# Moving the low-part subtraction of the MLP's hidden activation from VectorE to GpSimd

### What does this kernel compute?

```python
h = x @ w_in                        # 3072 x 384 by 384 x 2048
g = h * np.clip(h + 3.0, 0.0, 6.0) / 6.0
x2 = g @ w_out                      # 3072 x 2048 by 2048 x 384
...
out = (((x2 @ w1) * (x2 @ w2)) @ w3) @ w_out2
```

### Which lines change?

The subtraction that makes gL leaves VectorE's program and is put into GpSimd's, for slice n in the slot of slice n, ahead of a weight split in the same slot. The waits and semaphores stay the same: it waits for the cast of its slice and for the buffer of gL, and g_sb of slice n waits for gL of slice n-1, since both read the one g_sb.

```diff
@@ VectorE @@
-            def low_g(n):
-                dve.wait_ge(s["hswish_high"], n + 1)
-                if n >= 3:
-                    dve.wait_ge(s["mlp1_step"], n - 2)
-                dve.tensor_tensor(gL[:, (n % 3) * UNIT:(n % 3 + 1) * UNIT], g_sb[:, :],
-                                  gH[:, (n % 3) * UNIT:(n % 3 + 1) * UNIT].bitcast(F32),
-                                  ALU.subtract).then_inc(s["hswish_low"], 1)
...
                     if n is not None:
-                        if n >= 1:
-                            low_g(n - 1)
                         dve.wait_ge(s["relu_done"], n + 1)
                         if n >= 1:
                             dve.wait_ge(s["hswish_low"], n)
...
-            low_g(FT1 * NU - 1)
@@ GpSimd @@
+            def low_g(n):
+                pool.wait_ge(s["hswish_high"], n + 1)
+                if n >= 3:
+                    pool.wait_ge(s["mlp1_step"], n - 2)
+                pool.tensor_tensor(gL[:, (n % 3) * UNIT:(n % 3 + 1) * UNIT], g_sb[:, :],
+                                   gH[:, (n % 3) * UNIT:(n % 3 + 1) * UNIT].bitcast(F32),
+                                   ALU.subtract).then_inc(s["hswish_low"], 1)
+
             for u in units:
                 for sl in range(FT1):
+                    n = mlp_n(u, sl)
+                    if n is not None:
+                        low_g(n)
                     for i in SPLIT_W.get((u, sl), ()):
                         split_L(pool, i)
```

### What did one profiled run look like?

The page is one execution under the profiler, slowest core; times in us unless marked ns, Lnnn a source line. Parts: engine busy times, 40 slices in busy tenths (PEclk is TensorE's granted clock), DMA queues, the critical chain, the costliest instruction groups (busy, mean ns, idle before and its releaser), DMA issues.

```text
span 975.6 us, 14750 instructions
## 1 busy us (share of the span) xinstructions
PE 891.4 (91%) x5721; PEld 815.8 (84%) x5721; DVE 517.0 (53%) x797; ACT 431.6 (44%) x653; POOL 100.1 (10%) x72
## 2 busy tenths in 40 slices
PE   6954788889999898999898999999999999999996
PEld 3544687878999898999898999998888888888886
DVE  6639769769778678688687643463111111111110
ACT  5553654664575666565556322553122222222121
POOL 1012232000000000000000000001222221213121
PEclk9977799999999999999999999999999999999999
DMA  9694332353443532632731521601001010102001
GB/s 353 217 256 122 90 57 73 111 97 103 113 94 99 126 94 75 140 82 74 163 86 46 115 59 32 253 1 57 1 29 37 19 48 4 61 1 65 1 33 35
DMA packets 64473, 85.86 MB, mean 88 GB/s; under 512 B 6928, under 2 KB 50576, under 8 KB 64400
## 3 DMA queue, kind: packets, MB, share of 16 engines
q1 hardware_dynamic: 64400, 84.87, 31.5%
HBM read 45.22 MB, written 11.01 MB: 58 GB/s over the span
## 4 chain that ended last, share of the span: by engine, by line
PE 48%; DVE 19%; ACT 10%; issue 8%; SPq 8%; DMA 5%; DVEq 0%; ACTq 0%
PE hb L950 10%; PE acc L972 8%; PE hb L809 6%; PE bQ L950 5%; PE bR L950 5%; PE acc L829 5%; DMA F<-QKs 5%; PE bP L972 3%; SPq L349 2%; DVE g_sb L1272 2%; DVE gL L1225 2%; PE acc L903 2%; ACT t_sb L1058 2%; PE bQ L859 2%; DVE x_sb L1163 2%
## 5 line engine op out<-in xcount | busy, mean ns | idle before, releaser
L809 PE MATMUL hb<-xHL,winH 128*128 128x384 f32 x768 | 163.7, 348 | 10.9 <-DMA xHL<-yHL 7.6
L829 PE MATMUL acc<-gH,woutH 128*128 128x384 f32 x384 | 130.8, 341 | 18.5 <-DVE gL L1225 15.2
L809 PEld LDWEIGHTS hb<-xHL,winH 128*128 128x128 f32 x768 | 134.6, 192 | 14.0 <-DMA xHL<-yHL 8.3
L1365 POOL TENSOR_TENSOR pL<-p_sb,pH 128x512 fp32r<-128x512 f32 x48 | 67.0, 1396 | 737.5 <-ACT pH L1109 737.5
L1048 ACT CAST gH<-g_sb 128x384 fp32r<-128x384 f32 x128 | 65.8, 514 | 169.1 <-DVE g_sb L1272 169.1
L829 PE MATMUL acc<-gH,woutL 128*128 128x384 f32 x384 | 130.2, 339 | 0.0
L829 PE MATMUL acc<-gL,woutH 128*128 128x384 f32 x384 | 129.9, 338 | 0.0
L1272 DVE SCALAR_TENSOR_TENSOR g_sb<-t_sb,hb 128x384 f32<-128x384 f32 x128 | 70.9, 554 | 107.8 <-ACT t_sb L1058 102.2
L1058 ACT ACTIVATE t_sb<-hb,cst 128x384 f32<-128x384 f32 x128 | 74.1, 579 | 76.2 <-PE hb L809 76.1
L829 PEld LDWEIGHTS acc<-gH,woutH 128*128 128x128 f32 x384 | 72.9, 190 | 23.2 <-issue 21.2
L809 PE MATMUL hb<-xHL,winL 128*128 128x384 f32 x384 | 88.7, 339 | 0.0
(11 more groups left out here) (160 smaller groups left out, 1681.8 us busy)
## 6 DMA issues: line engine op xcount, KB each, us to landing
xHL<-yHL SPq DMA_DIRECT2D x48, 144.0 KB, 2.7
QKs<-in_qk_x_dram SPq DMA_DIRECT2D x8, 768.0 KB, 4.7
F<-QKc SPq DMA_DIRECT2D x16, 292.5 KB, 5.3
F<-QKs SPq DMA_DIRECT2D x16, 292.5 KB, 6.4
AR<-in_a_re_x_dram SPq DMA_DIRECT2D x8, 576.0 KB, 3.9
AI<-in_a_im_x_dram SPq DMA_DIRECT2D x8, 576.0 KB, 5.1
v_sb<-in_v_dram SPq DMA_DIRECT2D x24, 192.0 KB, 2.7
x_dram<-x_sb SPq DMA_DIRECT2D x24, 192.0 KB, 3.3
```

Of the source, the lines that this page charges most:

```text
L809: mm = pe.matmul(o, w[:, kk * DF1 + ft * P:kk * DF1 + (ft + 1) * P], xv(u)[:, 2 * kk + part, :], start=(i == 0), stop=(i == 8))
L829: mm = pe.matmul(acc[m][:, 0:UNIT], w[:, ft * DM + m * P:ft * DM + (m + 1) * P], gg[:, (n % 3) * UNIT:(n % 3 + 1) * UNIT], start=(ft == 0 ...
L1365: pool.tensor_tensor(pL[:, (n % 3) * UNIT2:(n % 3 + 1) * UNIT2], p_sb[:, (n % 2) * UNIT2:(n % 2 + 1) * UNIT2], pH[:, (n % 3) * UNIT2:(n % ...
```

### What were the times without the change?

| | |
|---|---|
| time, median of 3 (range) | 977.58 us (977.33 to 979.27) |
| profiled execution: its time, span | 977.33 us, 975.6 us |
| busy over the span: PE, DVE, ACT, POOL | 891.4, 517.0, 431.6, 100.1 us |
| 150 to 560 us: PE, DVE, ACT, POOL busy of 410 us | 379.42, 315.99, 238.97, 3.98 us |
| granted TensorE clock, 150 to 560 us | 0.99 |
| 560 to 640 us: PE, DVE busy of 80 us | 80.00, 37.85 us |
| gL pass on VectorE | x128, 77.2 us, mean 603 ns |
| g_sb pass on VectorE | x128, 70.9 us, mean 554 ns |

### What was expected?

TensorE was taken as the bound, busy 379 of 410 us from 150 to 560 us, with about 30 us to be had there. Terms: -12 + 16 = +4 us, giving 982 us, range 968 to 997 us.

### Faster or slower?

Slower: a run takes 0.6% more time than it did.

| | before | changed |
|---|---|---|
| time, median | 977.46 us (977.23 to 979.27) | 984.82 us (984.34 to 985.52) |
| profiled span | 975.6 us | 982.5 us |

The ratio is 1.006, with a 95% interval of 1.0039 to 1.0082: the changed kernel is slower. By the medians of the table the loss is 7.4 us. Four further executions of the changed kernel, which the table leaves out, took 980.63 to 984.38 us; by the ratio the loss is about 6 us (3.8 to 8.0 us).

A forecast was written before the change was run, and what follows sets the result against it.

The forecast's parts named there:

- packed slices, those that also carry preparation of attention factors, lose more than they save: In packed slices VectorE loses 1.0 us to GpSimd's pass and saves 0.64; over six units 16 us lost.
- gL comes earlier, a part of TensorE's 15.2 us of waits for it comes back, 12 us: TensorE waits less behind VectorE's gL and ScalarE starts sooner: 2 us for each of six units, 12 us gained.
- the same cut for slack (16 of 20 us): Of 20 us lost in packed slices, the slack of the two hidden buffers takes up a part, leaving 16 us.
- or the next g_sb waits for GpSimd: In packed slices, instead of VectorE's preparation being held 1.0 us, GpSimd is held until VectorE pauses, delaying the next g_sb.
- The other side, 965 us, if the passes seldom meet: GpSimd's and VectorE's passes seldom meet; most of the 15.2 us and ScalarE waits come back: 965 us; faster had chance 0.30.

### Why was the prediction right, and which of its terms were off?

**What made the kernel slower.** GpSimd's pass for gL holds VectorE's passes from SBUF to SBUF, and that costs more than VectorE's relief from its own pass brings. Without any pass for gL the kernel took 960.8 us, 18.1 us less than the kernel before beside it (978.9 us); with an idle pass of the same shape on GpSimd, whose result nobody reads, it took 985.0 us, 24.2 us more. The two together make +6.1 us, which is the measured loss (984.8 against 977.5 us, +7.4 us) within the uncertainty of about 2 us, so the waits on gL have at most those 2 us to answer for.

**Step: packed slices, those that also carry preparation of attention factors, lose more than they save.** The direction (982 us forecast, 984.8 measured) came from this, and it held. The forecast took eight to ten such meetings in a unit, and nine are in the trace between 197 and 270 us. It took 1.0 us of loss for each, the length of GpSimd's pass. The trace shows 0.7 to 0.8 us: VectorE's pass takes 2.05 instead of 1.36 us where GpSimd had waited for the VectorE pass before it, 2.07 instead of 1.36 where GpSimd began first, and a scalar pass 1.57 instead of 0.75. In all VectorE was busy 46.2 us longer with the idle pass beside it (493.6 against 447.4 us). A longer pass of GpSimd's costs more: a scalar pass of 0.75 us took 3.39 us beside a weight split of 3.67 us.

**Step: gL comes earlier, a part of TensorE's 15.2 us of waits for it comes back, 12 us.** TensorE's waits for gL did fall, from 15.2 to 1.4 us. But the size can't be kept. The forecast divided the gain into 12 us for order and waits and 0.64 us for the saved pass in each of 8 to 10 packed slices of six units; with nine packed slices and the same cut for slack (16 of 20 us) this makes 12 + 0.64 x 54 x 0.8 = 40 us of relief against 1.0 x 54 x 0.8 = 43 us of price. The runs gave 18.1 and 24.2 us. Both gross terms were about twice too large, and what kept the sum right was that they were too large together: that 982 came so near to 984.8 us is in part luck. What was missing is that VectorE's time isn't the kernel's: 69.6 us less of it (517.0 to 447.4) made the kernel 18.1 us shorter, a quarter, and 46.2 us more made it 24.2 us longer, a half, where the forecast let four fifths through. The saved passes are spread over all 128 slices, also those in which VectorE waits for TensorE anyway; the held passes are, by their cause, preparation work, and that sits in the packed slices. That this is why a held microsecond weighs double is argued from the rows (a unit without preparation took 65.2 us with the pass on VectorE, 66.2 us without it and 66.3 us with it on GpSimd), not shown by a run of its own.

**Step: or the next g_sb waits for GpSimd.** VectorE may overwrite g_sb only when the pass for gL has read it. The forecast left open whether VectorE's preparation or GpSimd would be held. Both are, in turn, pass by pass; GpSimd was not kept out until VectorE paused. VectorE did wait for gL, 13.6 us between 150 and 560 us, and the chain that ended last names GpSimd's gL with 9% of the span. Both are misleading. With two g_sb in turn those waits disappear and the kernel took 985.5 us, and its chain still names gL with 9%; with the idle pass, for which nobody waits, it took 985.0 us, and its chain names no pass of GpSimd's. The time is lost in the held passes. The rows also show where VectorE waited for gL: seven of its eleven waits, 1.7 us each and 12.1 of the 13.6 us, stand in the last or the first slice of a unit, where VectorE has no preparation to do and so has time to spare.

**The other side, 965 us, if the passes seldom meet.** They meet in nearly every packed slice, because GpSimd's pass is released by the cast of what VectorE has just made, while VectorE goes on with its preparation. The relief that this case counted on exists (the kernel without the pass took 960.8 us), but not with the pass on GpSimd.

**Which VectorE passes are held.** The held passes with two inputs in SBUF went from 1358 to 2072 ns and the scalar pass with one from 752 to 1568 ns. A pass that reads PSUM kept its 0.68 us inside a weight split of GpSimd's (158.89 and 159.50 us, beside 157.72 to 162.32), and a reduction with one SBUF input its 1.35 us (76.85 us, beside 75.51 to 80.10). The Trainium skill, "SBUF — State Buffer", section "SBUF: two separate sides", describes the shared pair of ports as "an exclusive lock, not a bandwidth split", held by whichever engine starts first, and counts among VectorE's users those that read two SBUF inputs or run in a two-port mode. The trace agrees for the passes with two inputs, for the pass that reads PSUM and for the reduction. That the scalar pass runs in a two-port mode is inferred from its pace (1152 columns in 752 ns, where the passes with two inputs need 1358), not shown.

### What carries over to other kernels?

An elementwise pass that is moved from VectorE to GpSimd is not wholly taken from VectorE: where the two meet, VectorE pays for GpSimd's pass in held passes from SBUF to SBUF. Count the meetings, above all when GpSimd's pass is released by VectorE's own last result, and compare with the pass that is saved, in the same slices. An idle twin on tiles that nobody waits for measures the price by itself, and leaving the pass out measures the relief: two runs that give the two terms of such a forecast one by one. A wait or a share of the chain behind the moved pass (here 13.6 us and 9%) doesn't show that it costs that much: taking the wait away changed nothing.

### What did the runs show of the hardware that was not expected?

The two engines take turns pass by pass, even when VectorE's passes follow each other without a gap: GpSimd, issued 0.7 us after the start of a 1.35 us pass, came in at its end, ahead of VectorE's next pass. Three scans of 384 columns in a row, 2.66 us together, took 3.45 us at 227.16 us, where GpSimd had begun its 1.02 us pass at 227.09: one hold for the group, 940 to 1200 ns a scan on average. And a held pass loses less than the whole of GpSimd's pass, 0.7 to 0.8 us beside 1.0 us.
